# Three queue moves in the attention loop: the next head's high half first on ScalarE, the reciprocal behind the low half on VectorE

## The chip, the cores and the metric

One core of a Trainium2 chip runs the whole program. The metric is the device time in microseconds; each run gives one time, and the median of the runs is compared.

## The reference

```python
def _attn_ref(q, k, v, proj):                       # 2 batches, 8 heads, 768 positions, 64 wide
    q_bits = (np.einsum('bhsd,dk->bhsk', q, proj) > 0)
    k_bits = (np.einsum('bhsd,dk->bhsk', k, proj) > 0)
    ...
    mask = q_bucket[:, :, :, None] == k_bucket[:, :, None, :]
    scores = np.where(mask, scale * np.matmul(q, k.transpose(0, 1, 3, 2)), -1000000000.0)
    scores = scores - np.max(scores, axis=-1, keepdims=True)
    attn = np.exp(scores)
    attn = attn / (np.sum(attn, axis=-1, keepdims=True) + 1e-09)
    return np.matmul(attn, v)
def _moe_ref(x, w_in, w_out, a, b):                 # 1536 tokens, 512 -> 2048 -> 512
    h = x @ w_in
    P = a[0] + a[1] * h + a[2] * h * h + a[3] * h * h * h
    Q = 1.0 + np.abs(b[0]) * np.abs(h) + np.abs(b[1]) * h * h
    return (P / (Q + 1e-06)) @ w_out
def _moe2_ref(x, w_in, w_out):
    h = x @ w_in
    return (h * np.clip(h + 3.0, 0.0, 6.0) / 6.0) @ w_out
```

The result of the attention goes through the first network, and its result through the second.

## The kernel before

The attention runs over 16 heads (`h`), in 8 pairs (`i`, with `u` 0 or 1 for the head of the pair). A head has six score tiles of 128 queries by 768 keys, and from the second pair on they are worked in two steps of three tiles (`three_tiles(i, u, g)`, g = 0 or 1; n is the number of the step's first tile). Every engine has an order written out by hand, and semaphores hold the orders together. After the attention, at about 222 us, come the two networks, in which TensorE runs without a gap.

A tile goes through these hands. TensorE makes the scores into `s_ps` (L903, L907). VectorE's `clamp` (L671) copies them to `probs` with a limit and takes the row minimum. ScalarE's `exponentials` (L453) applies the exponential in place and sums the rows. VectorE's `invert` (L676) takes the reciprocal of the sum. GpSimd's `normalise` (L412) multiplies the tile by it. TensorE's `turn_probs` (L917) transposes the tile in two halves of three blocks into `t_ps[0]` and `t_ps[1]`. ScalarE's `take_turned` (L463) copies the first half out, VectorE's `take_turned` (L686) the second. TensorE's `weigh` (L935) multiplies by the values.

TensorE's order in a step is: scores of n and n + 1, transposes of n - 3, in the first step of a pair the projections of the next pair (L879), half of `weigh` of the head two before, transposes of n - 2, scores of n + 2, transposes of n - 1. Each half of a tile's transposes waits until that half of the tile before it has been copied out of its one bank:

```python
for half in range(2):
    after(pe, (pt_act_made, pt_dve_made)[half], n)
```

Once in each head, in its first step (g = 0), the head h + 2 is prepared: ScalarE's `split_hi` (L447) makes the high half of its queries and keys, `q_main`, from `raw`; VectorE's `split_lo` (L662) then makes the low half, `q_cross`, from `raw` and `q_main`, and waits for `hi_made`; SyncE moves both to their places by DMA behind `hi_made` and `lo_made`. Head 2 prepares heads 3 and 4; heads 14 and 15 prepare none. In a head with u = 0, VectorE also makes the bucket bits (`threshold`, L633) from the projections, in front of `split_lo`. In the second step (g = 1) of pairs 3 to 6 ScalarE also makes high halves of early weights (L479).

Of the kernel before, what the change touches and what calls it, by code (L numbers as in the profile page):

```python
# [33 lines left out]
def bucket_attention_and_two_mlps(nc, q, k, v, proj, w_in0, w_out0, poly_a, poly_b, w_in1, w_out1, out):  # L34
# [39 lines left out]
    def after(engine, sem, count):  # L74

        if not isinstance(count, int) or count > 0:
            engine.wait_ge(sem, count)
# [6 lines left out]
    with ctx:  # L84
# [133 lines left out]
        def freed_by(engine, i, u, g):  # L218

            last = 2 * (i - (2 if u == 0 else 1)) + g  # L220
            if last >= 0:
                engine.wait_ge(pv_done, last + 1)

        def pt(i, u, g):

            return pt_first[i % 2][g] if u == 0 else pt_second[g]
# [15 lines left out]
        def early_slot(i):  # L242

            return i - EARLY_PAIR if EARLY_PAIR <= i < EARLY_PAIR + EARLY_SLOTS else None
# [190 lines left out]
        def _(act):  # L435
# [6 lines left out]
            def split_hi(h):  # L442

                i, u = divmod(h, 2)
                act.wait_ge(raw_in[i % 2][u], 32 * (i // 2 + 1))
                after(act, scored, TILES * (h - SETS + 1))
                nc.scalar.activation(q_main[h % SETS][:, :], raw[i % 2][u][:, :], ACT.Identity,  # L447
                                     scale=scale_col[:, 0:1]).then_inc(hi_made, 1)

            def exponentials(n, j):  # L450
                r = j % 4
                act.wait_ge(clamped, n + 1)
                nc.scalar.activation(probs[r][:, :], probs[r][:, :], ACT.Exp, scale=-1.0, bias=least[:, r:r + 1],  # L453
                                     accum_out=row_sum[:, r:r + 1]).then_inc(exped, 1)

            def take_turned(n):

                i, j = divmod(n, 2 * TILES)
                u, t = divmod(j, TILES)
                act.wait_ge(turned, 2 * n + 1)  # L460
                freed_by(act, i, u, t // GROUP)
                c = P * (t % GROUP)
                nc.scalar.activation(pt(i, u, t // GROUP)[:, 0:GROUP, c:c + P],  # L463
                                     t_ps[0][:, 0:HALF].rearrange("p (k q) -> p k q", k=GROUP),
                                     ACT.Copy).then_inc(pt_act_made, 1)

            def upper_x(e):

                act.wait_ge(pv_done, e + 1)
                nc.scalar.activation(x_group(x_hi, e), weigh_bank(e)[:, 0:HALF], ACT.Copy).then_inc(x_hi_made, 1)  # L470

            def split_weights(m, f, parts=(0, 1)):

                at = FT * m + f
                if m:
                    act.wait_ge(y_done, 2 * FT + f + 1)
                for j in parts:
                    act.wait_ge(w_in_sem[j], 16 * (at + 1))
                    nc.scalar.activation(slots[f][:, j, 0, :], w_raw[j][:, :], ACT.Copy).then_inc(w_hi_made, 1)  # L479

            def three_tiles(i, u, g):

                h, j = 2 * i + u, TILES * u + GROUP * g
                n = 2 * TILES * i + j
                if n > 2 * TILES:
                    take_turned(n - 4)
                    exponentials(n - 1, j - 1)
                exponentials(n, j)
                take_turned(n - 3)
                exponentials(n + 1, j + 1)  # L490
                if g == 0:
                    if h == 2:
                        split_hi(3)
                    if h + 2 < NHEAD:
                        split_hi(h + 2)
                if g == 1:
                    if early_slot(i) is not None:
                        split_weights(0, early_slot(i), (u,))
                    upper_x(h - 2)
                take_turned(n - 2)  # L500
# [20 lines left out]
            for i in range(1, PAIRS):  # L521
                for u in range(2):
                    three_tiles(i, u, 0)
                    three_tiles(i, u, 1)
# [89 lines left out]
        def _(dve):  # L614
# [13 lines left out]
            def threshold(i, rows=slice(0, P)):  # L628

                dve.wait_ge(bits_dot, i + 1)  # L630
                if i >= 2:
                    dve.wait_ge(main_in[(2 * i - 3) % SETS], placed(2 * i - 3))
                nc.vector.tensor_scalar(bits[i % 2][rows, :], p_ps[rows, 0:HALF], bit_col[rows, 0:1],  # L633
                                        bit_col[rows, 1:2], ALU.is_ge, ALU.mult).then_inc(bits_made, 1)
# [23 lines left out]
            def split_lo(h):  # L658

                c = h % SETS  # L660
                dve.wait_ge(hi_made, h + 1)
                nc.vector.scalar_tensor_tensor(q_cross[c][:, :], raw[h // 2 % 2][h % 2][:, :], scale_col[:, 0:1],  # L662
                                               q_main[c][:, :].bitcast(F32), ALU.mult, ALU.subtract)\
                    .then_inc(lo_made, 1)

            def clamp(n, j):

                r = j % 4
                dve.wait_ge(scored, n + 1)
                after(dve, turned, 2 * (n - 3))  # L670
                nc.vector.tensor_scalar(probs[r][:, :], s_ps[j % 2][:, 0:SEQ], MASKED, None, ALU.min, ALU.min,  # L671
                                        accum_out=least[:, r:r + 1]).then_inc(clamped, 1)

            def invert(n, j):
                dve.wait_ge(exped, n + 1)
                nc.vector.reciprocal(row_inv[:, j % 4:j % 4 + 1], row_sum[:, j % 4:j % 4 + 1])\  # L676
                    .then_inc(inverted, 1)

            def take_turned(n):

                i, j = divmod(n, 2 * TILES)
                u, t = divmod(j, TILES)
                dve.wait_ge(turned, 2 * n + 2)
                freed_by(dve, i, u, t // GROUP)
                c = P * (t % GROUP)
                nc.vector.tensor_copy(pt(i, u, t // GROUP)[:, GROUP:TILES, c:c + P],  # L686
                                      t_ps[1][:, 0:HALF].rearrange("p (k q) -> p k q", k=GROUP))\
                    .then_inc(pt_dve_made, 1)

            def lower_x(e):  # L690
                dve.wait_ge(x_hi_made, e + 1)
                nc.vector.tensor_tensor(x_group(x_lo, e), weigh_bank(e)[:, 0:HALF], x_group(x_hi, e).bitcast(F32),
                                        ALU.subtract).then_inc(x_ready, 1)

            def three_tiles(i, u, g):

                h, j = 2 * i + u, TILES * u + GROUP * g
                n = 2 * TILES * i + j
                if g == 0 and h >= 3:
                    lower_x(h - 3)  # L700
                clamp(n, j)
                clamp(n + 1, j + 1)
                invert(n - 1, j - 1)
                take_turned(n - 3)
                invert(n, j)
                if g == 0:
                    if h == 2:
                        split_lo(3)
                    if u == 0 and i + 1 < PAIRS:
                        threshold(i + 1)  # L710
                    if h + 2 < NHEAD:
                        split_lo(h + 2)
                take_turned(n - 2)
                clamp(n + 2, j + 2)
                invert(n + 1, j + 1)
                take_turned(n - 1)
# [32 lines left out]
            for i in range(1, PAIRS):  # L749
                for u in range(2):  # L750
                    three_tiles(i, u, 0)
                    three_tiles(i, u, 1)
# [335 lines left out]
```

## Time and profile before

| what | value |
|---|---|
| time, median of 3 runs | 760.35 us (760.32 to 762.03) |
| the profiled execution | 760.44 us, of which the span of its instructions is 758.7 us |
| granted TensorE clock, mean | 1.00 of full speed |
| busy share of the span | PE 98%, PEld 77%, DVE 63%, ACT 58%, POOL 23% |
| attention | from 0 to about 222 us |

PE is TensorE's matmuls, PEld its weight loads, DVE VectorE, ACT ScalarE, POOL GpSimd, SPq the queue of SyncE. A busy share is an average over the whole span; the attention and the networks have different limits.

### The profile page before, as it was taken

How to read it: one execution, taken by the hardware profiler on the slowest of the kernel's cores; microseconds unless marked ns; L12 is line 12 of the kernel's file. 1: busy time of each engine (PE TensorE's matmuls, PEld its weight loads, DVE VectorE, ACT ScalarE, POOL GpSimd, SP SyncE). 2: the span in 40 equal slices, each digit the busy share in tenths (PEclk: the TensorE clock that was granted, in tenths of full speed). 3: DMA queues.
4: the chain of work that ended last, by engine and by line, in shares of the span. 5: the costliest groups of instructions: out<-in, count | busy, mean ns of one | idle time of the engine just before them, and what ended most of it. 6: DMA issues, size and time to landing. Idle time of an engine off the chain costs nothing.

```text
span 758.7 us, 10926 instructions
## 1 busy us (share of the span) xinstructions
PE 745.4 (98%) x3724; PEld 583.3 (77%) x3724; DVE 478.9 (63%) x897; ACT 437.6 (58%) x785; POOL 171.7 (23%) x176
## 2 busy tenths in 40 slices
PE   8899999999999999999999999999999999999997
PEld 4666666666776888888888888888888888888886
DVE  7978777877767888899888988932223222232223
ACT  6777777777776888676767888842121212121211
POOL 3443354354431444000000454520000000000000
PEclk9999999999999999999999999999999999999999
DMA  6564534532300333000000233310000000010001
GB/s 188 120 159 122 144 93 127 148 91 68 90 1 29 101 94 99 14 0 0 0 0 0 81 87 102 93 55 1 1 1 21 34 0 0 0 56 0 1 1 56
DMA packets 35002, 43.22 MB, mean 57 GB/s; under 512 B 4160, under 2 KB 23312, under 8 KB 34960
## 3 DMA queue, kind: packets, MB, share of 16 engines
q1 hardware_dynamic: 34640, 42.15, 20.5%
q10 hardware_dynamic: 320, 0.53, 0.2%
q8 instruction: 24, 0.39, 0.2%
q14 instruction: 18, 0.15, 0.1%
HBM read 26.61 MB, written 3.15 MB: 39 GB/s over the span
## 4 chain that ended last, share of the span: by engine, by line
PE 90%; DVE 3%; ACT 2%; issue 2%; DMA 2%; SPq 0%; DVEq 0%; ACTq 0%
PE y_ps L1033 34%; PE h_ps L955 12%; PE h_ps L956 11%; PE h_ps L957 11%; PE t_ps L917 7%; PE o_ps L935 6%; PE s_ps L907 3%; PE s_ps L903 3%; DVE probs L671 1%; ACT probs L453 1%; DVE pt_first L686 1%; ACT q_main L447 1%; DMA k_cross<-q_cross 1%; DMA probs<-in_q 1%; PE p_ps L935 1%
## 5 line engine op out<-in xcount | busy, mean ns | idle before, releaser
L784 DVE SCALAR_TENSOR_TENSOR t_abs<-t_abs,h_ps 128x512 f32<-128x512 f32 x48 | 33.0, 687 | 186.4 <-ACT t_abs L539 186.4
L955 PE MATMUL h_ps<-x_hi,slot 128*128 (+1 forms) x384 | 149.8, 390 | 0.0
L956 PE MATMUL h_ps<-x_lo,slot 128*128 (+1 forms) x384 | 149.4, 389 | 0.0
L957 PE MATMUL h_ps<-x_hi,slot 128*128 (+1 forms) x384 | 149.4, 389 | 0.0
L539 ACT ACTIVATE t_abs<-h_ps,three_col 128x512 f32<-128x512 f32 x48 | 33.1, 689 | 190.5 <-PE h_ps L957 190.4
L419 POOL TENSOR_TENSOR slot<-w_raw,slot 128x512 fp32r<-128x512 f32 x64 | 81.7, 1295 | 207.1 <-ACT slot L479 207.1
L1033 PE MATMUL y_ps<-g_hi,slot 128*128 128x512 f32 x384 | 126.1, 389 | 0.0
L1033 PE MATMUL y_ps<-slot,g_hi 128*128 128x512 f32 x384 | 118.2, 389 | 0.0
L412 POOL TENSOR_SCALAR probs<-probs,row_inv 128x768 f32<-128x768 f32 x96 | 86.6, 910 | 119.6 <-DVE row_inv L676 119.5
L453 ACT ACTIVATE probs<-probs,least 128x768 f32<-128x768 f32 x96 | 89.9, 936 | 30.9 <-DVE probs L671 30.0
L671 DVE TENSOR_SCALAR_CACHE_REDUCE probs<-s_ps 128x768 f32<-128x768 f32 x96 | 91.5, 954 | 11.2 <-PE t_ps L917 8.6
L917 PE MATMUL t_ps<-ident,probs 128*128 128x128 f32 x576 | 83.8, 278 | 5.7 <-DVE pt_first L686 3.2
L917 PEld LDWEIGHTS t_ps<-ident,probs 128*128 128x128 f32 x576 | 63.3, 140 | 29.9 <-issue 16.7
L955 PEld LDWEIGHTS h_ps<-x_hi,slot 128*128 128x128 f32 x384 | 72.1, 188 | 15.4 <-issue 0.6
L1033 PEld LDWEIGHTS y_ps<-g_hi,slot 128*128 128x128 f32 x384 | 72.1, 188 | 15.2 <-DVE g_lo L790 0.2
L957 PEld LDWEIGHTS h_ps<-x_hi,slot 128*128 128x128 f32 x384 | 72.1, 188 | 15.1
L1033 PEld LDWEIGHTS y_ps<-slot,g_hi 128*128 128x128 f32 x384 | 72.1, 188 | 14.9
L956 PEld LDWEIGHTS h_ps<-x_lo,slot 128*128 128x128 f32 x384 | 72.1, 188 | 14.8
L1033 PE MATMUL y_ps<-g_lo,slot 128*128 128x512 f32 x192 | 74.7, 389 | 0.0
L1033 PE MATMUL y_ps<-slot,g_lo 128*128 128x512 f32 x192 | 74.7, 389 | 0.0
L903 PE MATMUL s_ps<-k_cross,q_cross 128*128 128x512 f32 x192 | 69.3, 368 | 2.1 <-DMA q_main<-bits_even 1.7
L935 PE MATMUL o_ps<-pt_first,v_nat 128*64 128x384 f32 x180 | 64.3, 494 | 0.0
(85 smaller groups left out, 1102.8 us busy)
## 6 DMA issues: line engine op xcount, KB each, us to landing
w_raw<-in_moe_w_in SPq DMA_DIRECT2D x32, 256.0 KB, 2.7
w_raw<-in_moe_w_out SPq DMA_DIRECT2D x32, 256.0 KB, 2.8
raw<-in_q SPq DMA_DIRECT2D x16, 192.0 KB, 3.2
v_nat<-in_v SPq DMA_DIRECT2D x16, 192.0 KB, 3.2
raw<-in_k SPq DMA_DIRECT2D x15, 192.0 KB, 3.6
k_main<-q_main SPq DMA_DIRECT2D x15, 192.0 KB, 2.6
k_cross<-q_main SPq DMA_DIRECT2D x15, 192.0 KB, 3.0
k_cross<-q_cross SPq DMA_DIRECT2D x15, 192.0 KB, 3.5
```

The source lines that it names most:

```text
L412: nc.gpsimd.tensor_scalar(probs[j % 4][:, :], probs[j % 4][:, :], row_inv[:, r:r + 1], 1.0, ALU.mult, ALU.mult).then_inc(normed, 1)
L419: nc.gpsimd.tensor_tensor(slots[f][:, j, 1, :], w_raw[j][:, :], slots[f][:, j, 0, :].bitcast(F32), ALU.subtract).then_inc(w_lo_made, 1)
L453: nc.scalar.activation(probs[r][:, :], probs[r][:, :], ACT.Exp, scale=-1.0, bias=least[:, r:r + 1], accum_out=row_sum[:, r:r + 1]).then_in ...
L539: nc.scalar.activation(t_abs[b][:, :], h_ps[b][:, :], ACT.Relu, bias=three_col[:, :])\
L671: nc.vector.tensor_scalar(probs[r][:, :], s_ps[j % 2][:, 0:SEQ], MASKED, None, ALU.min, ALU.min, accum_out=least[:, r:r + 1]).then_inc(cla ...
L903: mm(s_ps[j % 2][:, c0:c1], q_cross[c][:, rows], k_cross[c][:, c0:c1], start=True, stop=False)
L917: last = nc.tensor.transpose(t_ps[half][:, P * s:P * (s + 1)], probs[n % 4][:, c:c + P], ident[:, :])
L935: last = mm(weigh_bank(e)[D * u:D * (u + 1), 0:HALF], v_nat[i % 2][u][:, kt, :], pt(i, u, g)[:, kt, :], start=(kt == 0), stop=(kt == TILES ...
L955: mm(h_ps[b][:, :], w_hi, x_hi[:, kt, cols], start=(kt == 0), stop=False)
L956: mm(h_ps[b][:, :], w_hi, x_lo[:, kt, cols], start=False, stop=False)
L957: last = mm(h_ps[b][:, :], w_lo, x_hi[:, kt, cols], start=False, stop=(kt == KT - 1))
L1033: last = mm(y_ps[d][:, :], still, moving, start=(f == 0 and a == 0), stop=(f == FT - 1 and a == 2))
```

## The change

On ScalarE the order inside a step becomes: the last step's open copy and exponential, then `split_hi` (first step of a head only), then `take_turned(n - 3)`, then the exponentials of n and n + 1. Before, it was exponential n, copy n - 3, exponential n + 1, `split_hi`. The swap of the copy and the exponential of n holds for both steps of a head. On VectorE `invert(n)` goes from in front of `threshold` and `split_lo` to behind them; in the second step of a head its place is the same as before.

```diff
@@ ScalarE, three_tiles
                 if n > 2 * TILES:
                     take_turned(n - 4)
                     exponentials(n - 1, j - 1)
-                exponentials(n, j)
-                take_turned(n - 3)
-                exponentials(n + 1, j + 1)
                 if g == 0:
                     if h == 2:
                         split_hi(3)
                     if h + 2 < NHEAD:
                         split_hi(h + 2)
+                take_turned(n - 3)
+                exponentials(n, j)
+                exponentials(n + 1, j + 1)
                 if g == 1:
@@ VectorE, three_tiles
                 clamp(n + 1, j + 1)
                 invert(n - 1, j - 1)
                 take_turned(n - 3)
-                invert(n, j)
                 if g == 0:
                     if h == 2:
                         split_lo(3)
@@
                         threshold(i + 1)
                     if h + 2 < NHEAD:
                         split_lo(h + 2)
+                invert(n, j)
                 take_turned(n - 2)
                 clamp(n + 2, j + 2)
                 invert(n + 1, j + 1)
```

## Rows read from the trace of the kernel before

**Rows 1.** Waits between engines, whole span: total us, times, longest us.

```profile
DVE q_cross L662 <- ACT q_main L447: 15.5, 12, 1.7
```

**Rows 2.** Windows of single steps: length, then busy us (instructions) by engine, clock.

```profile
core 0: us, PE busy (x) PEld busy (x) DVE busy (x) ACT busy (x) POOL busy (x), PEclk, DMA share, GB/s
...
43.93:51.45 7.52, 6.73 (x45) 4.58 (x44) 5.86 (x15) 5.49 (x11) 2.71 (x3) 1.00 0.61 166
...
141.03:148.38 7.35, 7.33 (x54) 4.74 (x52) 6.27 (x16) 5.41 (x11) 2.93 (x4) 1.00 0.68 196
148.38:154.87 6.49, 6.49 (x45) 4.59 (x44) 4.62 (x13) 4.98 (x12) 3.71 (x4) 1.00 0.49 109
154.87:162.22 7.35, 6.73 (x46) 4.58 (x44) 5.70 (x15) 5.49 (x11) 2.94 (x4) 1.00 0.11 23
209.07:215.40 6.33, 6.33 (x46) 4.59 (x44) 4.95 (x14) 4.34 (x10) 2.70 (x3) 1.00 0.00 1
```

**Rows 3.** Timeline of PE, first step of head 11: start, duration, instruction, idle before.

```profile
156.37 0.82 PE L917 MATMUL t_ps<-ident,probs 128*128 128x128 f32 x6
...
159.21 0.88 PE L917 MATMUL t_ps<-ident,probs 128*128 128x128 f32 x6
...
160.86 0.52 PE L917 MATMUL t_ps<-ident,probs 128*128 128x128 f32 x3
161.91 0.55 PE L917 MATMUL t_ps<-ident,probs 128*128 128x128 f32 x3 [0.54 <-DVE pt_first L686]
```

**Rows 4.** Timeline of DVE, the same step.

```profile
157.32 0.96 DVE L671 TENSOR_SCALAR_CACHE_REDUCE probs<-s_ps 128x768 f32<-128x768 f32 x1 [0.16 <-PE t_ps L917]
...
158.20 0.16 DVE L676 RECIPROCAL row_inv<-row_sum 128x1 f32<-128x1 f32 x1
158.28 0.54 DVE L686 COPY pt_first<-t_ps 128x384 f32<-128x384 f32 x1
158.73 0.15 DVE L676 RECIPROCAL row_inv<-row_sum 128x1 f32<-128x1 f32 x1
160.37 1.02 DVE L662 SCALAR_TENSOR_TENSOR q_cross<-raw,scale_col,q_main 128x768 fp32r<-128x768 f32 x1 [1.49 <-ACT q_main L447]
161.31 0.55 DVE L686 COPY pt_first<-t_ps 128x384 f32<-128x384 f32 x1
```

**Rows 5.** Timeline of ACT, the same step.

```profile
155.33 0.94 ACT L453 ACTIVATE probs<-probs,least 128x768 f32<-128x768 f32 x1
...
157.19 0.94 ACT L453 ACTIVATE probs<-probs,least 128x768 f32<-128x768 f32 x1 [0.84 <-DVE probs L671]
...
158.13 0.47 ACT L463 ACTIVATE pt_first<-t_ps 128x384 f32<-128x384 f32 x1
158.50 0.92 ACT L453 ACTIVATE probs<-probs,least 128x768 f32<-128x768 f32 x1
...
159.42 0.92 ACT L447 ACTIVATE q_main<-raw,scale_col 128x768 fp32r<-128x768 f32 x1
...
161.41 0.49 ACT L463 ACTIVATE pt_first<-t_ps 128x384 f32<-128x384 f32 x1 [0.70 <-PE t_ps L917]
```

**Rows 6.** Timeline of POOL, the same step.

```profile
158.56 1.79 POOL L412 TENSOR_SCALAR probs<-probs,row_inv 128x768 f32<-128x768 f32 x2 [2.07 <-DVE row_inv L676]
```

**Rows 7.** Timeline of POOL and DVE at 17 us, among the first pair's tiles.

```profile
17.71 0.91 POOL L412 TENSOR_SCALAR probs<-probs,row_inv 128x768 f32<-128x768 f32 x1 [0.49 <-DVE row_inv L676]
17.88 1.54 DVE L662 SCALAR_TENSOR_TENSOR q_cross<-raw,scale_col,q_main 128x768 fp32r<-128x768 f32 x1
```

**Rows 8.** Chain that ended last, projections in a head with u = 0.

```profile
143.34 0.78 PE p_ps L879 x8
```

**Rows 9.** Timeline of DVE, first step of head 2.

```profile
32.77 0.15 DVE L676 RECIPROCAL row_inv<-row_sum 128x1 f32<-128x1 f32 x1
...
35.18 0.67 DVE L633 TENSOR_SCALAR bits_even<-p_ps,bit_col 128x384 fp32r<-128x384 f32 x1
35.77 1.01 DVE L662 SCALAR_TENSOR_TENSOR q_cross<-raw,scale_col,q_main 128x768 fp32r<-128x768 f32 x1
36.70 0.55 DVE L686 COPY pt_second<-t_ps 128x384 f32<-128x384 f32 x1
```

## The prediction

> **What bounds the kernel now.** I read the busy shares first. TensorE is at 98%, so most of the span can't be won by reordering other engines, and the change touches only the attention. What can be won is time in which the attention's TensorE order stands still, so the next view is that of the waits. One of them names the objects of this change: VectorE stands idle 12 times, 15.5 us in all, in front of the low half, for ScalarE's high half [rows 1]. VectorE's idle time alone costs nothing; the question is who is queued behind it. The windows of single steps answer. I cut the attention at the first score matmul of each step. A step with nothing to prepare takes 6.33 us with TensorE busy for all of it; the first step of head 11 takes 7.35, that of head 3 takes 7.52, and TensorE is busy for only 6.73 of each [rows 2]. Of the six odd heads that prepare another (3, 5, 7, 9, 11, 13), two look like head 3 and four like head 11. A head with u = 0 has the projections besides, 0.78 us on the chain [rows 8], so its floor is 6.33 + 0.78 = 7.11; it takes 7.35 in heads 8, 10 and 12 (head 10 stands in [rows 2]) and 7.52, the length of head 3's, in heads 4 and 6.
>
> The timelines of head 11 show the cause. The last transposes of the step start with their first half at 160.86 and their second only at 161.91, after a wait for VectorE's copy [rows 3]. That copy starts at 161.31, right behind the low half, which began at 160.37 after 1.49 us of waiting for `q_main` [rows 4]. ScalarE made `q_main` at 159.42, last of its work in the step, though it had stood idle for 0.84 us ahead of the exponential of n [rows 5]. So the order on ScalarE sets when the low half is made, the low half holds the copy, and the copy holds TensorE.
>
> **ScalarE, worked out in head 11's step, which starts at 154.87.** The exponential of n - 1 ends at 155.33 + 0.94 = 156.27 [rows 5]. The high half follows: its data were loaded heads ago, and the scores of n - 1, the last readers of its buffer, are done when the step starts. It takes 0.92 and ends at 157.19, the moment at which the exponential of n started before: the idle 0.84 us covers nearly all of it. The copy of n - 3 can start 0.55 after its transposes (161.41 against 160.86 in [rows 3, 5]), at 156.37 + 0.55 = 156.92, so it runs from 157.19 to 157.66 by its full 0.47. The exponential of n runs to 158.60 (before: 158.13), that of n + 1 to 159.52 (before: 159.42). The copy of n - 2 can't start before 159.21 + 0.55 = 159.76. So ScalarE waits for TensorE again, 0.24 us in hand, and nothing of the move lands on the path. If the cover were gone, the whole 0.92 would shift the exponentials, and after the 0.24 some 0.7 per head would reach the last transposes.
>
> In the second steps the swap lets the exponential of n wait for the copy of n - 3, some 0.45 us. The exponential of n + 1 starts when VectorE's clamp of n + 1 lets it, and that clamp waits for TensorE, as in [rows 4]; the copy and the exponential of n fit in front of it. I cost this at nothing; it would cost up to 0.47 in steps where ScalarE is already late. Those are the eight with early weights, which take 6.49 to 6.51 against 6.33 [rows 2].
>
> **VectorE.** The reciprocal of n - 1 and the copy of n - 3 stay at 158.20 and 158.28. The low half finds `q_main` ready and can start where the reciprocal of n stood, at 158.73 [rows 4]. But GpSimd's normalisation of n - 1 has started 0.17 us before, at 158.56 [rows 6]. Exactly this meeting occurs once in the trace: at 17.71 a normalisation starts, at 17.88 a low half of the same shape, and that one takes 1.54 us instead of 1.02 [rows 7]. I take 1.54 here. (Bounds: 1.02, if the overlap costs nothing; and 1.76, if it stands until the normalisation's recorded end, 158.56 + 0.91 = 159.47, and then takes 1.02.) The instruction behind a low half starts 0.08 before its end (161.31 against 160.37 + 1.02 in [rows 4]). So the reciprocal of n starts at 158.73 + 1.46 = 160.19 and the copy of n - 2 at 160.27. Its transposes allow it from 159.21 + 0.95 = 160.16 (the 0.95 from 157.32 against 156.37 in [rows 3, 4]). It ends at 160.82, and TensorE follows 0.05 later, as at 161.31 + 0.55 against 161.91: 160.87. In a step of 6.33 the second half of the last transposes is due 0.31 before the step's end (162.22 - 161.91), so at 154.87 + 6.33 - 0.31 = 160.89. It just fits. By 1.02 there is 0.1 left over (the copy then waits for its transposes); by 1.76 it is 0.2 late in each odd head.
>
> The Trainium skill, "SBUF — State Buffer", section "Who interferes with whom", says that a VectorE instruction with two SBUF inputs and a GpSimd instruction that reads SBUF can't run together: the later one is blocked until the earlier has finished. The low half reads `raw` and `q_main`, so the rule speaks against this place for it. The trace agrees that it is held, though for 0.52 us, and not to the recorded end of the normalisation; by the rule's words the low half would take the 1.76.
>
> In heads with u = 0 the bucket bits stand in front of the low half for 0.59 us (35.77 - 35.18 in [rows 9]), so it starts when the overlap is nearly over, and TensorE reaches the last transposes 0.78 later: no loss. The reciprocal of n itself comes 1.46 us later than now. Behind it stand GpSimd's normalisation of n, from 160.19 + 0.36 to 161.46 (the 0.36 from 158.20 against 158.56), and the transposes of n, due 1.5 into the next step, at 162.7. That is 1.2 us of cover; beyond it every us would cost one. SyncE's placing of the new head runs some 3 us earlier, for scores that are two heads away: nothing.
>
> **Head 2** prepares two heads. The copy that ends the wait starts at 36.70. With both high halves early, VectorE runs through from 32.77: 1.46 (low half, held by the normalisation), 0.59, 0.93 (36.70 - 35.77), 0.08 for the reciprocal, so the copy starts at 35.83 [rows 9]. Gain 0.87, and VectorE is still the last there.
>
> **The sum.** Odd heads: 2 x (7.52 - 6.33) + 4 x (7.35 - 6.33) = 6.46. Even heads: 2 x (7.52 - 7.11) + 3 x (7.35 - 7.11) = 1.54. Head 2: 0.87. Together 8.87. The networks behind it are TensorE's alone, so all of it reaches the end: 760.44 - 8.87 = 751.6 us. The profiled execution stands 0.09 above the median, which I leave.
>
> **The rivals.**
> (a) *VectorE stays last in the odd heads.* The low half is held until the normalisation's recorded end, or a little longer: 0.2 to 0.5 in each of six odd heads, and 0.2 in head 2. For it: the fit above has only 0.02 to spare. Against: the one row has 1.54. Time: 751.6 + 1.4 = 753.0, up to 754.8. The skill's rule, read literally, is this case.
> (b) *The change doesn't do what it says*: the high half moves and the step's length stays, because something else, say the scores' or the landing wait in `split_hi`, holds it to its old time, or another chain is as long. 760.4. Against: nothing in the step besides that copy stood against TensorE, and both waits are satisfied early.
> (c) *Slower: the exponentials behind the copy.* The swap holds in all 28 steps, and delays an exponential by some 0.45. If the way from the exponential over reciprocal and normalisation to the transposes had no slack, 28 x 0.45 = 12.6 would be paid against 8.87: 764.2. It decides once that slack is under 0.45. Against it: the 1.2 us above, and more in the second steps, where the reciprocal stays.
> (d) *More than forecast*: no hold at all by GpSimd gives head 2 another 0.5: 751.1; and if the eight second steps with early weights lost their 0.16 [rows 2] too, 749.8.
>
> **How the numbers follow.** Forecast 0.68, (a) 0.15, (b) 0.05, (c) 0.06, (d) 0.06. The forecast's own range is 751.1 to 752.6. The range of 8 in 10 goes from 750.5, part of (d), to 754.5, most of (a). A difference of 0.3%, 2.3 us, is about what this measurement can tell from none. Faster by more: forecast, (a) and (d), 0.89. Within: (b), 0.05. Slower: (c), 0.06.
>
> **What would show it.** Right: the wait of the low half for `q_main` falls from 15.5 to under 1 us; first steps of odd heads at 6.33 to 6.4 us, of even ones near 7.1, head 2's at 7.8; low halves of about 1.54 in odd heads and 1.02 in even ones; the second steps as now. A low half near 1.76 and a second half of transposes that still waits for VectorE's copy would be (a). Second steps that grow by 0.1 or more, with the first half waiting for ScalarE, would be the swap's price. The prediction is wrong if a transpose comes to wait for a normalisation.

## The result, and the profile after

| kernel | median, us | runs | ratio to before, 95% interval |
|---|---|---|---|
| before | 760.58 | 4 | |
| changed | 751.69 | 4 | 0.988 (0.9863 to 0.9897) |

The changed kernel is 8.9 us faster; 751.6 was forecast. Its profiled execution took 751.92 us, with a span of 750.2.

The windows of single steps of the changed kernel, cut as in [rows 2]: head 2's first step, head 3's, head 10's, head 10's second step, head 11's first step, and head 15's, which prepares nothing. Columns: length, busy us (instructions) of PE, PEld, DVE, ACT, POOL, clock, DMA.

```profile
29.26:37.08 7.82, 7.36 (x54) 4.74 (x52) 7.32 (x16) 6.43 (x14) 2.74 (x4) 1.00 0.51 126
...
43.42:49.74 6.32, 6.32 (x45) 4.59 (x44) 6.30 (x15) 5.05 (x11) 2.47 (x3) 1.00 0.62 149
...
135.01:142.12 7.11, 7.11 (x54) 4.74 (x52) 6.30 (x16) 5.05 (x11) 2.96 (x4) 1.00 0.75 206
142.12:148.61 6.49, 6.49 (x46) 4.60 (x44) 4.66 (x13) 5.23 (x12) 3.72 (x4) 1.00 0.23 53
148.61:154.93 6.32, 6.32 (x45) 4.58 (x44) 6.14 (x15) 5.04 (x11) 2.70 (x4) 1.00 0.29 65
...
200.52:206.85 6.33, 6.33 (x46) 4.59 (x44) 4.95 (x14) 4.47 (x10) 2.71 (x3) 1.00 0.00 1
```

First steps of odd heads went from 7.52 and 7.35 to 6.32, the length of a step with nothing to prepare, and TensorE is busy for all of it; those of even heads are at 7.11. Head 2's is the one that still has a gap. The second steps with early weights stayed at 6.49.

ScalarE in head 11's first step, which now starts at 148.61 (timeline: start, duration, instruction, idle before). It answers to [rows 5].

```profile
149.06 0.94 ACT L453 ACTIVATE probs<-probs,least 128x768 f32<-128x768 f32 x1
...
150.00 0.92 ACT L447 ACTIVATE q_main<-raw,scale_col 128x768 fp32r<-128x768 f32 x1
150.82 0.47 ACT L463 ACTIVATE pt_first<-t_ps 128x384 f32<-128x384 f32 x1
151.19 0.92 ACT L453 ACTIVATE probs<-probs,least 128x768 f32<-128x768 f32 x1
...
152.11 0.92 ACT L453 ACTIVATE probs<-probs,least 128x768 f32<-128x768 f32 x1
...
153.53 0.49 ACT L463 ACTIVATE pt_first<-t_ps 128x384 f32<-128x384 f32 x1 [0.40 <-PE t_ps L917]
```

The wait of 0.84 us for the clamp is gone; the high half stands in its place. The exponential of n + 1 starts 3.50 us into the step (152.11 - 148.61); before it was 3.63 (158.50 - 154.87). ScalarE is early for the copy of n - 2 by 0.40.

VectorE in the same step, beside [rows 4]:

```profile
152.01 0.54 DVE L686 COPY pt_first<-t_ps 128x384 f32<-128x384 f32 x1
152.47 1.54 DVE L662 SCALAR_TENSOR_TENSOR q_cross<-raw,scale_col,q_main 128x768 fp32r<-128x768 f32 x1
153.93 0.15 DVE L676 RECIPROCAL row_inv<-row_sum 128x1 f32<-128x1 f32 x1
154.00 0.53 DVE L686 COPY pt_first<-t_ps 128x384 f32<-128x384 f32 x1
```

and GpSimd, beside [rows 6]:

```profile
152.30 0.91 POOL L412 TENSOR_SCALAR probs<-probs,row_inv 128x768 f32<-128x768 f32 x1 [2.07 <-DVE row_inv L676]
154.28 0.91 POOL L412 TENSOR_SCALAR probs<-probs,row_inv 128x768 f32<-128x768 f32 x1 [1.08 <-DVE row_inv L676]
```

The low half no longer waits for `q_main`. It starts 0.17 us behind a normalisation and lasts 1.54, as in [rows 7]: it is *held*, which is said below of an instruction that lasts longer because one of another engine is under way. TensorE's row for the last transposes is one of six blocks again, without a wait. From head 2 on, the only wait of the transposes for a copy is head 2's:

```profile
36.77 0.55 PE L917 MATMUL t_ps<-ident,probs 128*128 128x128 f32 x3 [0.46 <-DVE pt_second L686]
...
154.36 0.82 PE L917 MATMUL t_ps<-ident,probs 128*128 128x128 f32 x6
```

The prediction named a transpose that comes to wait for a normalisation as the sign of being wrong. In the view of waits, weight loads of the transposes do wait for GpSimd, but the line is the same before and after, and the matmuls behind them show no idle time for it:

```profile
PEld t_ps L917 <- POOL probs L412: 4.6, 9, 0.6
```

Where the time came from can be read at two points, the first score of head 2 and the first matmul of the networks. Before:

```profile
28.91 0.48 PE L903 MATMUL s_ps<-k_cross,q_cross 128*128 128x512 f32 x1
...
221.72 0.48 PE L955 MATMUL h_ps<-x_hi,slot 128*128 128x512 f32 x1
```

After:

```profile
29.26 0.48 PE L903 MATMUL s_ps<-k_cross,q_cross 128*128 128x512 f32 x1
...
213.17 0.48 PE L955 MATMUL h_ps<-x_hi,slot 128*128 128x512 f32 x1
```

That stretch went from 192.81 to 183.91 us, 8.90 less. Behind it 537.0 us are left in both kernels (758.7 - 221.72 and 750.2 - 213.17). The part ahead of it, which the change doesn't touch, was 0.35 longer in this execution; between the profiled executions of the runs below, whose first part is the same code, that point lies anywhere from 28.72 to 31.32.

### The profile page after: what moved, and what is told of

It is laid out like the page before. It is cut to its first block, busy times and chain, and to the rows that moved or that the text cites. A ratio compares the mean times of both kernels' runs of the same rounds, so it can differ in the third digit from the quotient of the medians.

```text
span 750.2 us, 10926 instructions
## 1 busy us (share of the span) xinstructions
PE 742.5 (99%) x3724; PEld 583.5 (78%) x3724; DVE 482.4 (64%) x897; ACT 436.8 (58%) x785; POOL 172.0 (23%) x176
## 4 chain that ended last, share of the span: by engine, by line
PE 96%; DVE 2%; DMA 1%; issue 0%; ACT 0%; POOL 0%; SPq 0%; DVEq 0%; POOLq 0%
PE y_ps L1033 35%; PE h_ps L955 12%; PE h_ps L957 12%; PE h_ps L956 12%; PE t_ps L917 9%; PE o_ps L935 8%; PE s_ps L907 4%; PE s_ps L903 4%; DVE probs L671 1%; PE p_ps L935 1%; DMA raw<-in_q 1%; PE p_ps L879 1%; DVE q_cross L662 0%; POOL k_cross L405 0%; ACT probs L453 0%
## 5 line engine op out<-in xcount | busy, mean ns | idle before, releaser
L917 PE MATMUL t_ps<-ident,probs 128*128 128x128 f32 x576 | 81.3, 276 | 0.9 <-DVE pt_second L686 0.5
```

The source lines that it names most:

```text
L917: last = nc.tensor.transpose(t_ps[half][:, P * s:P * (s + 1)], probs[n % 4][:, c:c + P], ident[:, :])
```

## The experiments

The theory: the late place of the high half on ScalarE made VectorE's low half late, this the copy of n - 2, this TensorE; with it in front TensorE is the bound again. The rivals: that the swap costs, that the reciprocal's move is needed or is a gain of its own, and that what is left of VectorE's order has nothing to do with GpSimd. Ratios are to the kernel before, measured beside each run; its median was 760.61 in runs 1 to 4 and 760.62 in runs 5 to 8, against 760.58 beside the changed kernel.

**1. ScalarE's part alone.** The changed kernel with the reciprocal of n back in front:

```diff
                 take_turned(n - 3)
+                invert(n, j)
                 if g == 0:
...
-                invert(n, j)
                 take_turned(n - 2)
```

> ScalarE's part alone; the reciprocal of n stays in front of the low half. Theory (the place of the high half is the whole gain, and the low half, waiting longest, runs as soon as the normalisation of n - 1 lets it): the low half stays at about 1.5 us in odd heads, first steps of odd heads at 6.33, time 751.7. Rival (the move of the reciprocal is needed): the normalisation of n, released 0.36 us behind its reciprocal, follows directly on that of n - 1 and holds the low half for about 0.9 us more; the low half then lasts some 2.4 us in odd heads, the copy of n - 2 is 0.8 late, odd first steps take about 7.1, and the time is 751.7 + 6 x 0.8 = 756.5.

Measured: 752.43 us, ratio 0.9888 (0.9871 to 0.9904). Head 2's first step, and head 11's:

```profile
29.68:37.73 8.05, 7.35 (x53) 4.73 (x52) 6.95 (x16) 6.43 (x14) 3.62 (x4) 1.00 0.45 110
149.27:155.60 6.33, 6.33 (x45) 4.58 (x44) 6.08 (x15) 5.05 (x11) 3.63 (x4) 1.00 0.29 65
```

GpSimd and VectorE in head 11's step:

```profile
152.97 2.49 POOL L412 TENSOR_SCALAR probs<-probs,row_inv 128x768 f32<-128x768 f32 x2 [2.08 <-DVE row_inv L676]
```

```profile
153.13 0.16 DVE L676 RECIPROCAL row_inv<-row_sum 128x1 f32<-128x1 f32 x1
153.20 1.47 DVE L662 SCALAR_TENSOR_TENSOR q_cross<-raw,scale_col,q_main 128x768 fp32r<-128x768 f32 x1
154.60 0.54 DVE L686 COPY pt_first<-t_ps 128x384 f32<-128x384 f32 x1
```

The theory holds and the rival falls: the second normalisation, though released at once, doesn't get ahead. The two take 2.49 us instead of the 1.79 of [rows 6]. The row merges them; that it is the second which waits is read from the low half, whose 1.47 us are no longer than the 1.54 of the changed kernel, where no second one is queued. The copy starts 5.33 into the step (154.60 - 149.27), against 5.39 in the changed kernel (154.00 - 148.61). Head 2's step is 0.23 longer than with the whole change: there the reciprocal has to wait for its exponential, which comes behind two high halves, and both low halves wait behind it:

```profile
34.25 0.16 DVE L676 RECIPROCAL row_inv<-row_sum 128x1 f32<-128x1 f32 x1 [0.60 <-ACT probs L453]
```

Of the 0.69 us between the two profiled executions (752.61 and 751.92) 0.23 is this; 0.42 is the part ahead of head 2 (29.68 against 29.26). The medians differ by 0.74.

**2. VectorE's part alone.** The kernel before, with only the diff's second hunk.

> VectorE's move of the reciprocal alone; ScalarE's order as before. Theory: the low half still waits 15.5 us in all for the high half; the reciprocal, 0.08 us, now stands between the low half and the copy that ends the wait, in 12 first steps, so the time is 760.4 + 0.9 = 761.3. Rival (the reciprocal's move is itself a gain, because the normalisation of n no longer meets the low half): a time below 760, with low halves that are shorter than now.

Measured: 761.45 us, ratio 1.0011 (1.0001 to 1.0021). The wait for the high half, and a first step of an odd head:

```profile
DVE q_cross L662 <- ACT q_main L447: 16.3, 12, 1.7
```

```profile
157.88:165.28 7.40, 6.72 (x45) 4.57 (x43) 5.68 (x15) 5.48 (x11) 2.66 (x4) 1.00 0.11 24
```

The waits remain, and each first step is some 0.06 longer than in [rows 2]: the reciprocal now stands on the path. By itself this part is a small loss.

**3. The swap alone.** The kernel before, with the high half last as before:

```diff
+                take_turned(n - 3)
                 exponentials(n, j)
-                take_turned(n - 3)
                 exponentials(n + 1, j + 1)
                 if g == 0:
```

> Only the swap of the copy of n - 3 and the exponential of n on ScalarE, in all steps; the high half stays last and the reciprocal stays in front. Theory: the exponential of n + 1 starts when its clamp is done instead of behind a copy, so the high half starts some 0.18 us earlier in 12 first steps; 760.4 - 2.2 = 758.3, and the second steps stay at 6.33 and 6.5. Rival (the swap costs, since an exponential that is ready waits for a copy): second steps grow by 0.1 to 0.45, time above 761.

Measured: 758.0 us, ratio 0.9966 (0.9952 to 0.998). Head 11's first step, which starts at 153.47, and ScalarE in it:

```profile
153.47:160.65 7.18, 6.64 (x46) 4.58 (x44) 5.70 (x15) 5.60 (x11) 2.93 (x4) 1.00 0.11 24
```

```profile
156.91 0.93 ACT L453 ACTIVATE probs<-probs,least 128x768 f32<-128x768 f32 x1
...
157.85 0.92 ACT L447 ACTIVATE q_main<-raw,scale_col 128x768 fp32r<-128x768 f32 x1
```

The high half starts 4.38 into the step instead of 4.55 (159.42 - 154.87), and the step is 0.17 shorter. In heads 3 to 6, whose steps were at 7.52, the gain is 0.35 each; head 2 gains nothing, so eleven steps gain and not the twelve expected. 4 x 0.35 + 7 x 0.17 = 2.6, the whole difference. The second steps keep 6.33 and 6.50, so the swap costs nothing in any of them.

**4. The high half alone.** The kernel before, with only `split_hi` moved to the front:

```diff
                     exponentials(n - 1, j - 1)
+                if g == 0:
+                    if h == 2:
+                        split_hi(3)
+                    if h + 2 < NHEAD:
+                        split_hi(h + 2)
                 exponentials(n, j)
                 take_turned(n - 3)
                 exponentials(n + 1, j + 1)
-                if g == 0:
-                    if h == 2:
-                        split_hi(3)
-                    if h + 2 < NHEAD:
-                        split_hi(h + 2)
```

> Only the high half is moved to the front on ScalarE; exponential of n before the copy of n - 3, and the reciprocal of n in front of the low half, as before. Theory: the same 751.7 as the whole change, all first steps at 6.33 and 7.11 but head 2's. Rival of the first run here too: low halves of 2.4 us in odd heads and 756.5. If this kernel and ScalarE's part alone come out alike, the swap is worth nothing once the high half is in front.

Measured: 751.92 us, ratio 0.989 (0.9873 to 0.9906), beside 751.69 for the whole change. All steps have the changed kernel's lengths to 0.02 us, head 2's with 7.83 too. This one move is the gain; the other two are worth nothing measurable once it is made.

**5. The copy a little later.** The changed kernel, and in odd first steps four reciprocals into a spare column, which change nothing of the result:

```diff
+        spare = sb("spare", [P, 64])
...
                         split_lo(h + 2)
+                    if u == 1 and h + 2 < NHEAD:
+                        for s in range(4):
+                            nc.vector.reciprocal(spare[:, 4 * i + s:4 * i + s + 1], scale_col[:, :])
                 invert(n, j)
```

> The whole change, and in the six odd first steps four idle reciprocals of one column (0.08 us each, into a column that nobody reads) between the low half and the copy of n - 2; what is computed stays. Theory (the held low half leaves the copy some 0.02 to 0.1 us ahead of its due time): the copy comes 0.32 later, TensorE waits 0.22 to 0.3 in each odd first step, which take about 6.6, and the time is 751.7 + 6 x 0.25 = 753.2. Rival (with the high half early, the copy is far off the path): 751.7, odd first steps at 6.33.

Measured: 752.7 us, ratio 0.9894 (0.9877 to 0.991). Head 11's first step, and VectorE in it (the edit shifts the line numbers):

```profile
149.05:155.58 6.53, 6.53 (x45) 4.57 (x44) 6.37 (x19) 5.25 (x11) 2.66 (x4) 1.00 0.28 64
```

```profile
154.38 0.33 DVE L715 RECIPROCAL spare<-scale_col 128x1 f32<-128x1 f32 x4
154.63 0.14 DVE L677 RECIPROCAL row_inv<-row_sum 128x1 f32<-128x1 f32 x1
154.69 0.53 DVE L687 COPY pt_first<-t_ps 128x384 f32<-128x384 f32 x1
```

The copy starts 5.64 into the step, 0.25 later than in the changed kernel, and the step grows by 0.2: the copy had some 0.05 us to spare. 6 x 0.2 = 1.2; the medians differ by 1.0. So VectorE is all but the bound of these odd steps. The four took 0.25 together, less than the 0.32 expected, hence the smaller price.

**6. Both reciprocals behind the low half.** The changed kernel with the reciprocal of n - 1 moved too, in first steps only:

```diff
-                invert(n - 1, j - 1)
+                if g == 1:
+                    invert(n - 1, j - 1)
                 take_turned(n - 3)
...
                         split_lo(h + 2)
+                    invert(n - 1, j - 1)
                 invert(n, j)
```

> The whole change, and in first steps the reciprocal of n - 1 too goes behind the low half, so that no normalisation runs when the low half starts. Theory of the hold: all low halves but that of the first pair take 1.02 us. The normalisation of n - 1 then ends some 1.4 us later, about 0.3 behind the due time of its transposes in odd first steps, 0.1 in even ones, 0.4 in head 2: TensorE waits for GpSimd, and the time is about 751.7 + 2.7 = 754.4. Rival (the low half takes 1.54 for another reason, as where it lies in the step): low halves stay at 1.54 in odd heads.

Measured: 754.87 us, ratio 0.9924 (0.9907 to 0.994). The durations of all 15 low halves (min, median, max), and head 11's first step with GpSimd's normalisations of n - 1 and n:

```profile
L662 DVE SCALAR_TENSOR_TENSOR q_cross<-raw,scale_col,q_main x15: 1008/1010/1548, 11.0 to 181.2; 128x768 fp32r<-128x768 f32 x15
```

```profile
150.47:157.15 6.68, 6.54 (x45) 4.59 (x43) 6.07 (x15) 5.05 (x11) 2.74 (x4) 1.00 0.38 85
```

```profile
155.55 1.80 POOL L412 TENSOR_SCALAR probs<-probs,row_inv 128x768 f32<-128x768 f32 x2 [3.48 <-DVE row_inv L676]
```

With no normalisation under way the low half takes 1.01 in the same place; only the one at 18 us, untouched here, has 1.55. The 0.52 is GpSimd's doing. But the hold is the cheaper of the two: the last transposes of the step now wait for the late normalisation, which ends at 155.55 + 0.91 = 156.46; they start at 156.52, 6.05 into the step instead of 5.75. The steps are longer by 0.35 in an odd head, 0.16 in an even one and 0.38 in head 2, 6 x 0.35 + 5 x 0.16 + 0.38 = 3.3 us in all.

**7 and 8. Two steps further.** The 6.49 of the second steps looked like the same illness: the weights' high half and `x_hi` stand in front of the copy of n - 2. Run 7 puts the weights where the next head's high half now stands; run 8 also puts head 2's first low half ahead of the normalisation that holds it:

```diff
                     exponentials(n - 1, j - 1)
+                if g == 1 and early_slot(i) is not None:
+                    split_weights(0, early_slot(i), (u,))
...
                 if g == 1:
-                    if early_slot(i) is not None:
-                        split_weights(0, early_slot(i), (u,))
                     upper_x(h - 2)
... VectorE, run 8 only
+                if g == 0 and h == 2:
+                    split_lo(3)
                 take_turned(n - 3)
                 if g == 0:
-                    if h == 2:
-                        split_lo(3)
```

> The whole change, and in the second steps with early weights their high half goes to the same place as the next head's: right behind the exponential of n - 1, into the time in which ScalarE waits for the transposes of n - 3. Theory: ScalarE's copy of n - 2 is then in time, these eight second steps take 6.33 instead of 6.50, and the time is 751.7 - 8 x 0.16 = 750.4. Rival (the 0.16 comes from GpSimd's low half of the weights or from the loads): second steps stay at 6.5, time 751.7.

> As the run before, and in head 2's first step VectorE makes the low half of head 3 ahead of the copy of n - 3. Theory: this low half starts before the normalisation of n - 1, is not held (about 1.02), and the normalisation is held instead; the copy of n - 2 comes 0.45 earlier, head 2's first step takes about 7.3 instead of 7.82, and the time is about 750.0. Rival (the copy of n - 3, now behind a low half, or the held normalisation comes late for the transposes): head 2's step stays at 7.8 or grows.

Measured: 750.33 us, ratio 0.9863 (0.9847 to 0.988), and 750.08, ratio 0.9858 (0.9841 to 0.9874). In run 8, head 10's second step and head 2's first step:

```profile
141.09:147.41 6.32, 6.32 (x45) 4.59 (x44) 4.49 (x13) 5.27 (x12) 3.54 (x4) 1.00 0.24 54
...
29.46:36.73 7.27, 7.27 (x53) 4.72 (x52) 6.78 (x16) 6.14 (x14) 3.31 (x4) 1.00 0.49 120
```

Both do what was expected: 6.49 becomes 6.32 in all eight second steps, 7.82 becomes 7.27. In the kernel before, the step behind mostly gave this 0.17 back: a second step of 6.50 was followed by a first step of 7.35, one of 6.33 by a first step of 7.52, and both pairs take 13.85. So the first gap seems to have hidden the second, until the change closed it; the weights' move by itself was not run. In head 2 the low half now starts first and keeps its 1.00 us, and the normalisation, which starts 0.29 later, is the one held, 1.49 instead of 0.91:

```profile
32.86 1.00 DVE L662 SCALAR_TENSOR_TENSOR q_cross<-raw,scale_col,q_main 128x768 fp32r<-128x768 f32 x1
```

```profile
33.15 1.49 POOL L412 TENSOR_SCALAR probs<-probs,row_inv 128x768 f32<-128x768 f32 x1 [1.98 <-DVE row_inv L676]
```

Every step from head 2 on now has its floor but for 0.16 in head 2. The medians of the two runs differ by 0.25, less than the 0.55 of the step; the spans of their profiled executions are alike, 748.5, because the part ahead of head 2 differs by 0.46 (29.00 and 29.46).

## Why the prediction was right

**ScalarE.** The high half was placed 1.40 into the step and came at 1.39; the copy of n - 3 at 2.32, measured 2.21; the copy of n - 2 was to be ready in time with 0.24 in hand, measured 0.40. The differences are the 0.1 by which instructions that don't wait overlap, left out of the working. That the swap costs nothing held in every second step, and run 3 shows it by itself; what the prediction did not say is that alone it is worth 2.6 us: the high half, left last, stands behind the exponential of n + 1, and the swap lets that start 0.19 earlier in the step (156.91 - 153.47 = 3.44 against 3.63).

One reading in the prediction is not right: against (b) it says that nothing but VectorE's copy stood against TensorE. ScalarE's own copy of n - 2 stood behind the high half too:

```profile
160.25 0.47 ACT L463 ACTIVATE pt_first<-t_ps 128x384 f32<-128x384 f32 x1
```

The first half of the last transposes started behind it, at 160.86. That is 0.36 behind the last score matmul (160.50), where the changed kernel has 0.12 (154.36 - 154.24). In head 3 the timeline names this wait:

```profile
50.09 0.52 PE L917 MATMUL t_ps<-ident,probs 128*128 128x128 f32 x3 [0.25 <-ACT pt_first L463]
```

VectorE's copy came later still and hid these 0.24 us, and the move of the high half takes both waits away, so the sum is not touched. A cure for VectorE's copy alone would, by these rows, have left them; no run here tried one.

**VectorE.** The low half was to start 3.86 into the step and last 1.54, and the copy to follow at 5.40: measured 3.86, 1.54 and 5.39. The choice of the one row at 17 us over the bounds 1.02 and 1.76 was the step that could have failed, and one row is thin ground for a fit with 0.02 to spare. Run 6 shows that the hold is GpSimd's, and run 5 that the remaining slack is real and small, about 0.05 us, where the prediction had 0.02.

**The sum.** Odd and even heads came to the floors of 6.33 and 7.11, head 2 to 7.82, as worked out; 8.87 was forecast and 8.90 came out between the two points. The step lengths bear this out, not the medians, whose ratio is known to some 1.3 us only. The cover of 1.2 us behind the reciprocal of n is there too: its normalisation ends at 154.28 + 0.91 = 155.19, and the transposes of n start 1.5 into the next step, at 156.43.

**The rivals.** (a), the low half held until the recorded end of the normalisation, didn't occur: eight of the 15 low halves were held by a normalisation, and none took more than 1.55. (b) is excluded by the steps' lengths, and by run 4, where the high half's move by itself brings them; (c) by the second steps, and by run 3. Neither half of (d) came by itself, but both could be had: the 0.16 of the second steps in run 7, the 0.5 of head 2 in run 8.

The change has three moves, and the prediction took them as one. The high half's move by itself earns the whole time (run 4). The swap by itself earns 2.6 us (run 3), but nothing on top of the high half's move. The reciprocal's move is a loss of 0.06 per first step without the others; with them, it takes back the 0.23 us that the swap costs head 2 (run 1).

## What to carry to other kernels

When one engine's wait is blamed on another, look for where the other had stood idle earlier in the same step: here work with early inputs fitted there at no cost, and run 7 shows that the same look found the next place. Cost a moved instruction by the best precedent in the trace, including one that meets the same neighbour on another engine. And take a change of three moves apart on the chip before copying all three.

## What the runs showed of the hardware

A hold between VectorE and GpSimd appears as no wait in the views read here; it sits inside the duration of the instruction that came second: 1.54 against 1.01 us for the low half, 1.49 against 0.91 for the normalisation. By the recorded times, the first one lets go before its recorded end: a normalisation of 0.91 us held the low half until 0.69 us after its start (152.30 to 152.47 + 0.52), so the literal 1.76 was too much. The point stays put when the two meet elsewhere. In run 1 the low half starts 0.23 behind the normalisation and takes 1.47, which gives 0.69 again (0.23 + 1.47 - 1.01). In run 4's head 2 it starts 0.57 behind (33.46 and 32.89) and takes 1.14, which gives 0.70. In head 4 of the changed kernel it starts 0.75 behind (60.51 and 59.76), is not held, and takes 1.01.

In runs 1 and 4 GpSimd had a second normalisation ready, and the low half still ran between the two. Who would go first if both stood waiting is not shown by that: in [rows 6] the second of two normalisations starts 0.88 behind the first (1.79 - 0.91), and by then the low half had been let go for 0.19.
